# Attention: scores of the last query tile in two halves of 288 keys, and the unit of its last 64 keys transposed into O's bank

## The edit

T4's scores, 576 columns, were a product group of 512 columns in bank 0 and one of 64 in bank 1. They become two groups of 288 columns, one in each bank; the maximum and the exponential of T4 read them as a 2 x 288 pattern. Unit 6 is transposed into the unused columns 640 to 767 of O instead of the ring, and is issued right after unit 5, ahead of T4's scores. The ring's banks go by the parity of the unit within the pair. In the last pair VectorE copies units 5 and 6 before it stages x_lo of the dense tile 1, not after.

```diff
--- before.py
+++ after.py
@@ -178,6 +178,7 @@
         S = ps("S", [P, 4, 512], pst)
         O = ps("O", [P, 1024], pst)
         ring = ps("ring", [P, 2, 512], pst)
+        LAST = O[:, SEQ + BLOCK:SEQ + BLOCK + P]
         pst.close()
         pst = ExitStack()
         H = ps("H", [P, 2, 1024], pst)
@@ -238,9 +239,11 @@
         w_lo_done = sem("w_lo_done")
 
         s_flat = S[:, :, :].rearrange("p a n -> p (a n)")
-        s_col = {"A3": 0, "A2": 512, "A0": 896, "B3": 1024, "B2": 1536, "B0": 1920, "A1": 1024, "B1": 1536, "T4": 0}
+        s_col = {"A3": 0, "A2": 512, "A0": 896, "B3": 1024, "B2": 1536, "B0": 1920, "A1": 1024, "B1": 1536}
 
         def scores_of(name):
+            if name == "T4":
+                return S[:, 0:2, 0:SEQ // 2]
             return s_flat[:, s_col[name]:s_col[name] + REGIONS[R[name]][2]]
 
         def both(b, c):
@@ -628,7 +631,10 @@
                     r = R[name]
                     width = REGIONS[r][2]
                     act.wait_ge(max_done, n * NR + BANK_MAX.get(name, r + 1))
-                    nc.scalar.activation(prob[:, POFF[name]:POFF[name] + width], scores_of(name), ACT.Exp,
+                    to = prob[:, POFF[name]:POFF[name] + width]
+                    if name == "T4":
+                        to = to.rearrange("p (a n) -> p a n", a=2)
+                    nc.scalar.activation(to, scores_of(name), ACT.Exp,
                                          bias=nmax[:, r:r + 1], accum_out=psum_[:, r:r + 1]).then_inc(exp_done, 1)
 
             def unit(i, u, bank):
@@ -667,7 +673,7 @@
 
             def act_body(b, c, last):
                 i = both(b, c)
-                bank = lambda u: (NU * c + u) % 2
+                bank = lambda u: u % 2
                 unit(i, 0, bank(0))
                 unit(i, 2, bank(2))
                 if not last:
@@ -859,7 +865,7 @@
                 for name in names:
                     r = R[name]
                     dve.wait_ge(s_ready, n * NR + BANK_READY.get(name, r + 1))
-                    nc.vector.tensor_reduce(nmax[:, r:r + 1], scores_of(name), AX.X, ALU.max,
+                    nc.vector.tensor_reduce(nmax[:, r:r + 1], scores_of(name), AX.XY if name == "T4" else AX.X, ALU.max,
                                             negate=True).then_inc(max_done, 1)
 
             def inverses(n, g):
@@ -873,7 +879,7 @@
                 dve.wait_ge(unit_ready, i * NU + (u + 1))
                 rows = BLOCK if u == 6 else P
                 nc.vector.tensor_copy(probT[0:rows, 512 * u:512 * u + unit_width(u)],
-                                      ring[0:rows, bank, 0:unit_width(u)]).then_inc(ev_dve, 1)
+                                      LAST[0:rows] if u == 6 else ring[0:rows, bank, 0:unit_width(u)]).then_inc(ev_dve, 1)
 
             def split_lo(b, c):
                 i = both(b, c)
@@ -973,7 +979,7 @@
                     inverses(i + 1, 1)
                 if last:
                     row_max(0, 0)
-                    chain(0, 0, lambda: (stage(1), unit(i, 5, bank(5)), unit(i, 6, bank(6))))
+                    chain(0, 0, lambda: (unit(i, 5, bank(5)), unit(i, 6, bank(6)), stage(1)))
                 else:
                     unit(i, 5, bank(5))
                     unit(i, 6, bank(6))
@@ -1372,9 +1378,11 @@
 
                 for tile in tiles:
                     if tile == 4:
-                        for lo, hi in ((0, 512), (512, SEQ)):
+                        half = SEQ // 2
+                        for part_of_keys in range(2):
                             for m, (q, k) in enumerate(terms):
-                                last = T.matmul(s_flat[:, lo:hi], q[:, u, 4 * P:QW], k[:, u, lo:hi], start=(m == 0), stop=(m == 2))
+                                last = T.matmul(S[:, part_of_keys, 0:half], q[:, u, 4 * P:QW],
+                                                k[:, u, half * part_of_keys:half * part_of_keys + half], start=(m == 0), stop=(m == 2))
                         last.then_inc(s_ready, 1)
                         continue
                     names = [f"{x}{tile}" for x in "AB"]
@@ -1392,7 +1400,8 @@
                 wait_reg(pe, norm_done, i * NR + (max(regions) + 1))
                 for m, (name, j) in enumerate(UNITS[u]):
                     keys = BLOCK if j == 4 else P
-                    last = T.transpose(ring[0:keys, bank, P * m:P * m + P],
+                    to = ring[0:keys, bank, P * m:P * m + P] if u < 6 else LAST[0:keys]
+                    last = T.transpose(to,
                                        prob[:, POFF[name] + P * j:POFF[name] + P * j + keys], ident[:])
                 last.then_inc(unit_ready, 1)
 
@@ -1441,7 +1450,7 @@
             def pe_body(b, c, last):
                 i = both(b, c)
                 u, un = c % 2, (c + 1) % 2
-                bank = lambda x: (NU * c + x) % 2
+                bank = lambda x: x % 2
                 pe.wait_ge(ev_dve, i * len(UNIT_DVE) + 1)
                 unit(i, 0, bank(0))
                 unit(i, 1, bank(1))
@@ -1466,14 +1475,13 @@
                 values(i, u, (2, 0))
                 unit(i, 4, bank(4))
                 unit(i, 5, bank(5))
+                unit(i, 6, bank(6))
                 if not last:
                     wait_reg(pe, exp_done, i * NR + (NR + 4))
                     scores(i + 1, un, (4,))
-                wait_reg(pe, *unit_out(i, 4))
-                unit(i, 6, bank(6))
-                if not last:
                     pe.wait_ge(exp_done, i * NR + (NR + NR1))
                     scores(i + 1, un, (1,))
+                wait_reg(pe, *unit_out(i, 4))
                 values(i, u, (1,))
                 wait_reg(pe, *unit_out(i, 6))
                 values(i, u, (4,), done=True)
```

## The program it belongs to

```python
# q, k, v: (4, 8, 576, 64); block = 64
scores = scale * np.matmul(q, k.transpose(0, 1, 3, 2))
mask = block_i >= block_j            # position // 64 of query and key
scores = np.where(mask, scores, -1000000000.0)
scores = scores - np.max(scores, axis=-1, keepdims=True)
attn = np.exp(scores)
attn = attn / (np.sum(attn, axis=-1, keepdims=True) + 1e-09)
return np.matmul(attn, v)
```

## Where the time went without the edit

| what | value |
|---|---|
| time, median of 3 runs | 674.11 us (672.15 to 674.72) |
| the profiled execution: time, span | 669.64 us, 667.9 us |
| TensorE matmuls busy over the span | 643.3 us (96%) |
| VectorE, ScalarE, GpSimd busy | 67%, 49%, 33% |
| stretch 20 to 200 us: TensorE busy | 178.52 of 180.00 us |
| the same stretch: VectorE, ScalarE, GpSimd | 147.38, 125.19, 100.56 us |
| granted clock of TensorE, 20 to 200 us | 1.00 |

### One profiled run, no edit

One profiled execution on the slowest core, in us unless ns is written; L12 is line 12 of the kernel. 1 busy time (PEld: TensorE's weight loads), 2 busy tenths in 40 slices (PEclk: granted clock), 3 DMA queues, 4 the chain that ended last, 5 costly groups with the idle time before them and its releaser, 6 DMA issues.

```text
span 667.9 us, 14758 instructions
## 1 busy us (share of the span) xinstructions
PE 643.3 (96%) x4246; PEld 527.3 (79%) x4247; DVE 448.9 (67%) x1057; ACT 325.4 (49%) x700; POOL 218.4 (33%) x305
## 2 busy tenths in 40 slices
PE   6999999999999999999999988999999989999995
PEld 5888888888788888887888776678888867888884
DVE  6889898988638989889999876372222277273221
ACT  4767767777434445444444473262122266263211
POOL 4666566666311222212234263211111111111111
PEclk9999999999999999999999999999999999999999
DMA  6233434432030100100105152552311188241111
GB/s 198 84 104 105 132 93 118 127 87 73 2 158 32 59 36 31 63 31 35 62 32 171 35 115 61 174 175 90 115 47 47 37 266 269 79 157 32 47 32 41
DMA packets 33576, 61.02 MB, mean 91 GB/s; under 512 B 9713, under 2 KB 10865, under 8 KB 33410
## 3 DMA queue, kind: packets, MB, share of 16 engines
q1 hardware_dynamic: 29458, 49.77, 24.0%
q0 software_dynamic: 3936, 10.51, 4.7%
q10 hardware_dynamic: 144, 0.29, 0.2%
HBM read 47.24 MB, written 13.84 MB: 91 GB/s over the span
## 4 chain that ended last, share of the span: by engine, by line
PE 85%; DVE 5%; issue 3%; ACT 3%; DMA 2%; SPq 0%; ACTq 0%; DVEq 0%; POOL 0%; POOLq 0%
PE H L1436 15%; PE OE L1596 14%; PE HE L1596 14%; PE OUT L1493 12%; PE ring L1395 8%; PE O L1410 7%; PE S L1384 6%; PE HTP L1590 2%; PE TR L1513 2%; PE S L1377 2%; DMA raw<-in_w 1%; PE XTP L1574 1%; ACT wx L724 1%; DVE wx L1246 1%; DVE scr L943 1%
## 5 line engine op out<-in xcount | busy, mean ns | idle before, releaser
L1596 PE MATMUL OE<-wx,t_hi 128*128 (+1 forms) x320 | 103.5, 405 | 2.6 <-DVE t_lo L1267 1.5
L516 POOL TENSOR_SCALAR prob<-prob,rinv 128x512 f32<-128x512 f32 (+2 forms) x144 | 84.2, 602 | 56.9 <-DVE rinv L870 56.9
L1596 PE MATMUL HE<-wx,x_hi 128*128 (+1 forms) x320 | 102.2, 401 | 0.4 <-DVE x_lo L1262 0.3
L1003 DVE SCALAR_TENSOR_TENSOR dot<-x,emb_b 128x512 bf16<-128x512 f32 x120 | 90.7, 791 | 0.0
L1493 PE MATMUL OUT<-wx,t_hi 128*128 128x512 f32 x288 | 89.6, 392 | 1.0 <-DVE t_lo L993 1.0
L631 ACT ACTIVATE prob<-S,nmax 128x512 f32<-128x512 f32 (+2 forms) x144 | 77.7, 561 | 24.0 <-DVE nmax L862 24.0
L1436 PE MATMUL H<-wx,x_hi 128*128 128x512 f32 x288 | 81.4, 404 | 0.4 <-ACT embT L744 0.3
L862 DVE TENSOR_REDUCE nmax<-S 128x1 f32<-128x512 f32 (+2 forms) x144 | 65.6, 510 | 10.2 <-PE S L1387 9.6
L773 ACT ACTIVATE scr<-HE 128x512 f32<-128x512 f32 x40 | 23.9, 596 | 98.4 <-PE HE L1596 97.6
L1596 PEld LDWEIGHTS HE<-wx,x_hi 128*128 128x128 f32 x320 | 59.0, 190 | 12.5 <-issue 0.7
L1267 DVE TENSOR_TENSOR t_lo<-HTP,t_hi 128x512 fp32r<-128x512 f32 x40 | 27.6, 691 | 61.2 <-ACT t_hi L778 61.2
(11 more groups left out here) (200 smaller groups left out, 1180.1 us busy)
## 6 DMA issues: line engine op xcount, KB each, us to landing
raw<-in_w SPq DMA_DIRECT2D x40, 512.0 KB, 4.5
x_rows<-x SPq DMA_DIRECT2D x18, 256.0 KB, 2.3
k_raw<-in_kT SPq DMA_DIRECT2D x15, 288.0 KB, 3.2
vm<-in_v_main SPq DMA_DIRECT2D x16, 256.0 KB, 2.6
wraw<-in_w_moe SPq DMA_DIRECT2D x16, 256.0 KB, 3.4
x_rows_ahead<-x SPq DMA_DIRECT2D x14, 256.0 KB, 2.1
q_raw<-in_qT SPq DMA_DIRECT2D x16, 144.0 KB, 3.0
q_raw<-in_qT SPq DMA_DIRECT2D x16, 128.0 KB, 2.7
```

Source lines behind the costliest of these rows:

```text
L516: nc.gpsimd.tensor_scalar(p, p, rinv[:, r:r + 1], 1.0, ALU.mult, ALU.mult).then_inc(norm_done, 1)
L1003: last = nc.vector.scalar_tensor_tensor(dot[:, e, :], x2[:, u, :], 1.0, emb_b[:, e, :], ALU.mult, ALU.mult, accum_out=logits[:, bass.ds(t, ...
L1596: mm = T.matmul(to, x[:, k, :], wx[:, bass.ds(par, 1), part, chunk, :].rearrange("p o n -> p (o n)"), start=(first and n == 0), stop=(last ...
```

## Timing with the edit

Run time stayed within half a per cent, down by 0.49%.

The changed kernel takes 671.1 us (median of 22 runs, 667.6 to 674.43) against 674.08 us for the kernel before beside it (22 runs). The ratio is 0.9951, 95% interval 0.9934 to 0.9968, that is about 3.3 us faster (2.2 to 4.4 us). The forecast was 668.1 us, a gain of 6 us; the time lies inside the range, 0.2 us from its upper end of 671.3 us, and the gain is about half of the one forecast. The forecast gave a gain of over 0.5% a chance of 0.85; the measured 0.49% (0.32 to 0.66%) lies on that border.

A forecast was written before the change was run, and what follows sets the result against it. TensorE's work was taken as the bound, almost level with the maximum and exponentials chain. Gains of 5.3 to 6.3 us (fifteen bodies), 0.2 and 0.6 us, summed as about 6.4, taken as 6.0, gave 668.1 us, range 665.5 to 671.3.

The forecast's parts named there:

- What bounds the attention: Steady pair: set by TensorE's own work and, almost level, VectorE's maximum of T4 and the exponentials after it; 10.22 us.
- So the 0.17 us wait goes too: Ahead of the next pair's scores: T4's maximum starts about 0.35 us earlier, so the wait for ScalarE's last exponential goes.
- 0.25 us less in each pair: T4's scores on TensorE: six even products of 288 columns take about 0.78 us instead of 1.03 us.
- The first T4: The very first T4 scores, beside those issued in the fifteen bodies: 0.2 us more gained.
- The last pair: TensorE's 0.94 us wait for the copies of units 5 and 6, behind x_lo's staging, shrinks by about 0.6 us.
- The strongest way to no gain: Maximum and exponential over two banks, or the copy from O's bank, slow by 0.2 us each; kernel takes 673.5 us.
- The sum: Whole kernel: the gains add up to about 6.4 us, taken as 6.0 us because the two chains meet closely.

The follow-up runs named there:

- the halves alone: The kernel before with only T4's scores, maximum and exponential changed, to two halves of 288 keys; 671.3 us, ratio 0.9956.
- added products: The changed kernel with unused products of 256 columns, over 128 and 64 rows, added in the last pair ahead of the dense layer's first product; 690.33 us, single run.
- the order alone: The changed kernel with T4's scores put back to 512 and 64 columns, all else of the change kept; 673.15 us, ratio 0.9993.

## Afterwards

### Why the prediction was right on the side and wrong on the size

- **What bounds the attention.** The prediction took TensorE's stream as the bound, almost level with the chain of VectorE's maximum of T4 (the region of the last query tile) and ScalarE's last exponentials. The first half is right: what left TensorE's stream came back in time. The second is wrong: there was at most 0.03 us a pair to win on the chain.
- **The main cause of the gain** is that T4's six products became even. With the halves alone in the kernel before, the pair went from 10.24 to 10.06 us and the kernel took 671.3 us, as the whole change does (10.05 us and 671.1 us). Fifteen pairs at 0.19 us are 2.8 us of the 3.4 us by which tile 1 of the dense layer begins earlier.
- **The step that failed most: "So the 0.17 us wait goes too".** The trace put a gap of 0.17 us ahead of the next pair's scores down to ScalarE's exponential, and the prediction counted it as a wait that an earlier exponential would remove, 2.6 us over 15 pairs. With the transposes of T4's last 64 keys moved ahead and T4's scores left as they were, the exponentials ended 0.20 us earlier against TensorE's scores, yet the pair went only from 10.24 to 10.21 us. Over the kernel before, the changed one and three variants the exponentials ended 0.09 to 0.29 us ahead of the scores, and in the steady pair read from each trace TensorE took 1.02 to 1.03 us from the eight transposes ahead of the scores to the scores. The gap is TensorE's own. It stands where the operands change from 128 rows to 64: eight such transposes took 0.85 us where products over 128 rows followed. When products over 128 and over 64 rows alternated with nothing to wait for, each switch took 0.19 us, while products of one shape ran 0.12 us apart even behind satisfied waits. The Trainium skill, page "TensorEngine Tiling (Array Packing)", section "Key Properties", says that a change of the tiling mode drains TensorE. By that rule the gap stays whatever ScalarE does, and the trace agrees, with 1.03 us before and after.
- **A term sized too large: T4's products, "0.25 us less in each pair".** The prediction set six products at the sustained 0.13 us, 0.78 us, against 1.03 us. But 0.08 us of the 1.03 us belongs to the first product behind the transposes: 0.31 us for it, where the other two of 512 columns took 0.23 to 0.24 us. This part stayed: the first product of 288 takes 0.22 us, the others 0.12 to 0.14 us. With the halves alone the six took 0.87 us, so 0.16 us were saved. The other 0.03 us of the pair's 0.19 us lie between T4's products and the scores that follow them (A1), where one transpose stands (0.20 us with the halves alone, 0.23 us before); why is open.
- **The first T4**, ahead of the first pair, gave 0.15 us where 0.2 us were counted: from its start to A1's scores it was 1.14 us (11.68 to 12.82) before and 0.99 us (11.59 to 12.58) after.
- **The last pair**, forecast at 0.6 us, gave 0.40 us: from the transposes of units 2 and 3 to the dense layer's next product it was 7.12 us (175.70 to 182.82) and became 6.72 us (172.73 to 179.45). TensorE's waits in it went from 0.49 + 0.94 us to 0.23 + 0.69 us, and up to the last tile's values the earlier copies gave the 0.6 us. But the next dense product waits for x_lo, the low parts of its operand, which VectorE now stages last; the staging took 1.15 us instead of 0.68 us and ended at 179.31 us. From the couples that end the pair to that product it was 0.46 us (178.99 to 179.45) instead of 0.26 us (182.56 to 182.82), so 0.20 us went back. The prediction put nothing on x_lo's later place.
- **The strongest way to no gain**, slower reads over two banks, did not come: the three maxima of T4, A1 and B1 took 1.42 us instead of 1.40 us, the exponential of T4 0.74 us as before.
- **The sum** as measured: 2.8 + 0.15 + 0.40 = 3.35 us, against 3.37 us between the two starts of the dense layer's tile 1 and a ratio of 0.9951 (0.9934 to 0.9968). The prediction's own terms (5.3 to 6.3, 0.2 and 0.6 us) add up to 6.1 to 7.1 us, not to its 6.4 us. The measured time lay inside the forecast range by 0.2 us only: the width of the range held it, not the terms.

### What to carry to other kernels

A small gap on a saturated engine with a releaser's name on it is not yet a wait that can be won: look whether gaps of the same length stand where that releaser has no part, as at the next change from transposes to scores over 64 rows here (0.17 us, marked "issue", in the kernel before already), and compare the releaser's end with the gap's end. In a dense stream of products the price of an instruction is the distance of the starts, and the first product behind the transposes (0.08 us more than the next) and the switch into the next shape are fixed parts that stayed here when the columns were dealt out anew. Three products of 64 columns that cost 0.25 us together, where 0.45 ns a column makes 0.03 us for each, are worth evening out.

### What the runs showed of the hardware

- A switch of TensorE between products over 128 rows and couples over 64 rows cost 0.19 us, with no wait in the stream. In that alternating stretch the profile counted TensorE as busy 5.00 of 5.00 us, and no row was marked idle: the price shows only in the starts.
- A satisfied wait ahead of a product cost nothing: 17 products, 8 of them behind such waits, ran 0.12 us apart.
- The granted clock fell while shapes alternated; that the alternation was the reason was not tried. In the added products it was 1.00 from 172 to 177 us (the 2.4 GHz level), while TensorE did a product and a couple in turn, 0.31 us from start to start, and 0.50 from 177 to 184.5 us (the 1.2 GHz level). The two windows are:

```profile
172.00:177.00 5.00, 5.00 (x25) 2.96 (x25) 0.00 (x0) 0.00 (x0) 0.00 (x0) 1.00 0.00 0
177.00:184.50 7.50, 7.50 (x24) 4.19 (x24) 0.00 (x0) 0.00 (x0) 0.00 (x0) 0.50 0.00 0
```

  The columns are the stretch, its length, the busy time and count of TensorE, weight loads, VectorE, ScalarE and GpSimd, then the granted clock, the DMA share and GB/s. The added products took 16.4 us (168.46 to 184.84) where 10 to 13 us were expected. The repeated alternation took 8.0 us of them (176.84 to 184.84), the same work at the higher clock 5.0 us (171.82 to 176.84).
- GpSimd's multiplications by the inverse sums got slower: six took 3.64 us before, 4.08 us in the changed kernel, 4.26 us with the halves alone and 3.65 us with the order alone. They lie off the path. Why they go with the halves was not tried.
